# Attention and two MLPs: the product with V in plain float32, one head of a pair in each half of the array's columns

**Profile.** The page is one execution under the profiler, slowest core; times in us unless marked ns, Lnnn a source line. Parts: engine busy times, 40 slices in busy tenths (PEclk is TensorE's granted clock), DMA queues, the critical chain, the costliest instruction groups (busy, mean ns, idle before and its releaser), DMA issues.

```text
span 1031.4 us, 22363 instructions
## 1 busy us (share of the span) xinstructions
PE 1002.6 (97%) x7120; PEld 947.6 (92%) x7120; DVE 595.3 (58%) x1473; ACT 499.8 (48%) x1093; POOL 540.6 (52%) x834
## 2 busy tenths in 40 slices
PE   4999999999999998999999999999999999999998
PEld 4999999999999988999999999999999988888886
DVE  5899999999999996552323232323233554344443
ACT  3777777777777776442323332323332433222231
POOL 4777777777777795864333333333347332332321
PEclk9899999999999999999999999999999999999999
DMA  3121212122121342000001010102012211111101
GB/s 92 42 68 46 73 46 66 57 80 79 48 66 46 105 124 74 1 25 24 24 24 31 18 36 9 44 2 76 0 37 84 90 50 51 42 43 49 41 31 31
DMA packets 56409, 50.88 MB, mean 49 GB/s; under 512 B 15152, under 2 KB 47920, under 8 KB 56368
## 3 DMA queue, kind: packets, MB, share of 16 engines
q1 hardware_dynamic: 42608, 36.19, 12.0%
q10 hardware_dynamic: 13760, 14.16, 4.1%
HBM read 36.18 MB, written 14.16 MB: 49 GB/s over the span
## 4 chain that ended last, share of the span: by engine, by line
PE 93%; DVE 3%; issue 2%; ACT 2%; POOL 0%; DMA 0%; ACTq 0%; DVEq 0%; SPq 0%; POOLq 0%
PE rows_ps L1142 19%; PE bank_d L1092 12%; PE rows_ps L1197 10%; PE rows_ps L1108 9%; PE turn_a L1161 5%; PE turn_b L1161 5%; PE bank_d L1161 5%; PE bank_c L1161 5%; PE bank_d L1219 5%; PE bank_c L1219 5%; PE turn_a L1070 4%; PE bank_c L1058 4%; PE turn_b L1074 2%; DVE probs L642 2%; PE turn_a L1207 1%
## 5 line engine op out<-in xcount | busy, mean ns | idle before, releaser
L404 POOL TENSOR_TENSOR act_l<-gate,act_h 128x288 fp32r<-128x288 f32 x128 | 103.3, 807 | 225.3 <-ACT act_h L924 225.3
L704 DVE TENSOR_TENSOR gate<-rows_ps,half_relu 128x288 f32<-128x288 f32 x128 | 58.6, 458 | 265.3 <-ACT half_relu L920 265.3
L1142 PE MATMUL rows_ps<-x_h,wi_h 128*128 128x288 f32 x512 | 151.5, 296 | 0.5 <-issue 0.5
L1142 PE MATMUL rows_ps<-x_h,wi_l 128*128 128x288 f32 x512 | 151.2, 295 | 0.0
L1142 PE MATMUL rows_ps<-x_l,wi_h 128*128 128x288 f32 x512 | 150.5, 294 | 0.0
L445 POOL TENSOR_SCALAR probs<-probs,row_inv 128x576 f32<-128x576 f32 x144 | 108.0, 750 | 62.8 <-DVE row_inv L655 62.4
L924 ACT ACTIVATE act_h<-gate 128x288 fp32r<-128x288 f32 x128 | 57.0, 445 | 153.8 <-PE bank_d L1161 89.9
L1108 PE MATMUL rows_ps<-k_t,q_t 128*128 128x288 f32 x640 | 114.9, 306 | 7.8 <-DVE probs L642 6.8
L920 ACT ACTIVATE half_relu<-rows_ps,halves 128x288 f32<-128x288 f32 x128 | 64.1, 501 | 119.9 <-PE rows_ps L1142 119.6
L636 DVE TENSOR_REDUCE row_max<-rows_ps 128x1 f32<-128x576 f32 x144 | 108.6, 754 | 20.4 <-PE rows_ps L1108 17.6
L1092 PE MATMUL bank_d<-p_h,v_h 128*128 128x256 f32 (+1 forms) x400 | 117.9, 295 | 1.5 <-ACT x_sb L862 0.4
(11 more groups left out here) (154 smaller groups left out, 2688.5 us busy)
## 6 DMA issues: line engine op xcount, KB each, us to landing
stage<-in_moe_w_in SPq DMA_DIRECT2D x24, 256.0 KB, 2.8
x_raw<-x_scratch SPq DMA_DIRECT2D x8, 576.0 KB, 3.9
x_scratch<-x_sb ACTq DMA_DIRECT2D x8, 576.0 KB, 3.1
q_raw<-in_q SPq DMA_DIRECT2D x16, 256.0 KB, 2.8
k_raw<-in_k SPq DMA_DIRECT2D x16, 256.0 KB, 3.0
v_raw<-in_v SPq DMA_DIRECT2D x16, 256.0 KB, 2.6
x_scratch<-x_sb ACTq DMA_DIRECT2D x32, 128.0 KB, 1.8
wo_raw<-in_moe_w_out SPq DMA_DIRECT2D x8, 512.0 KB, 4.1
```

Of the source, the lines that this page charges most:

```text
L404: pool.tensor_tensor(dst, src, rounded.bitcast(F32), ALU.subtract).then_inc(done, 1)
L1142: ins = pe.matmul(rows_ps[:, 0, m % 2, 0:CH], w[:, t, P * f:P * f + P], x[:, e, t, :], start=(i == 0), stop=(i == len(jobs) - 1))
```

**Timings so far.**

- median time: 1031.84 us
- profiled execution: span: 1031.4 us
- TensorE products busy: 1002.6 us (97%), 7120 products
- TensorE weight loads busy: 947.6 us (92%)
- VectorE / ScalarE / GpSimd busy: 595.3 / 499.8 / 540.6 us
- chain that ended last: TensorE: 93% of the span
- DMA: 50.88 MB, 49 GB/s over the span

**Task.**

```python
def _attn_ref(q, k, v, tau):
    scale = 1.0 / np.sqrt(q.shape[-1])
    scores = scale * np.matmul(q, k.transpose(0, 1, 3, 2))
    thresh = np.max(scores, axis=-1, keepdims=True) - tau
    scores = np.where(scores >= thresh, scores, -1000000000.0)
    scores = scores - np.max(scores, axis=-1, keepdims=True)
    attn = np.exp(scores)
    attn = attn / (np.sum(attn, axis=-1, keepdims=True) + 1e-09)
    return np.matmul(attn, v).astype(np.float32)
...
    x = np.ascontiguousarray(attn_out.transpose(0, 2, 1, 3)).reshape(B * S, H * D)
    x = _moe_ref(x=x, **moe_kwargs)
    return _moe2_ref(x=x, **moe2_kwargs)
```

**Patch.** V is no longer split. `v_raw` has a buffer for each pair of two, and the turned probabilities are copied as plain float32 (`p_t`): blocks 0 to 2 by ScalarE, blocks 3 and 4 by VectorE. A pair is weighed in two groups, one of 256 query rows of each head and one of 320, which takes in the remainder tile. For each block of keys there are two products, one for each head, with 64 columns of V as weights; the first writes partitions 0 to 63 of the bank and the second 64 to 127. The products of a group are spread over three slots, behind the score of the slot. Two stores of x a pair replace three.

```diff
-    FIRST_PART = [8, 8, 8, 9, 9]
+    WEIGH_AT = {3: (0, 0, 0, 2), 4: (1, 0, 2, 4), 5: (2, 0, 4, 5), 8: (0, 1, 0, 2), 0: (1, 1, 2, 4), 1: (2, 1, 4, 5)}
...
-        v_h = place(att, "v_h", [P, 2, NB, 2 * D], F32R)
-        v_l = place(att, "v_l", [P, 2, NB, 2 * D], F32R)
...
+        v_raw = place(att, "v_raw", [P, 2, 2, NB, D])
...
-        p_h = place(att, "p_h", [P, 2, NB, 2 * P], F32R)
-        p_l = place(att, "p_l", [P, 2, NB, 2 * P], F32R)
+        p_t = [place(att, "p_t0", [P, 2, NB, 2 * P]), place(att, "p_t1", [P, 2, NB, WIDE])]
...
-            def split_v(d, e, h):
...
-                hi(v_h[:, e, :, cols], v_raw[:, h, :, :], v_split)
...
-                lo(v_l[:, e, :, cols], v_raw[:, h, :, :], v_h[:, e, :, cols], v_split)
...
-            def lo_turned(d, m, u):
...
+            def copy_b(d, m):
+                need(dve, x_summed, 2 * GROUPS, d, summed_before(m))
+                need(dve, turned, 2 * BODY, d, 2 * m + 2)
+                dve.tensor_copy(p_at(m, 3, NB), turned_as(m, turn_b, 2)).then_inc(b_copied, 1)
...
-            def hi_turned(d, m):
...
+            def copy_a(d, m):
+                need(act, x_summed, 2 * GROUPS, d, summed_before(m))
                 need(act, turned, 2 * BODY, d, 2 * m + 1)
...
+                act.activation(p_at(m, 0, 3), turned_as(m, turn_a, 3), ACT.Copy).then_inc(a_copied, 1)
...
-            def weigh(d, m, part):
...
-                jobs = [(b, v, p) for b in range(NB) for v, p in ((v_h, p_h), (v_l, p_h), (v_h, p_l))]
...
-                    ins = pe.matmul(x_bank[:, at:at + n], v[:, e, b, :], p[:, r, b, 0:n],
-                                    start=(i == 0), stop=(i == len(jobs) - 1))
...
+            def weigh(d, m, g, b0, b1):
+
+                pair = m // TILES
+                e = pair % 2
+                if b0 == 0:
+                    need(pe, a_copied, BODY, d, m + 1)
+                    need(pe, b_copied, BODY, d, m + 1)
+                    need(pe, v_loaded[e], 32, d, 32 * (pair // 2 + 1))
+                    need(pe, x_copied, 2 * GROUPS, d, GROUPS * pair + g)
+                n = WIDE if g else 2 * P
+                for b in range(b0, b1):
+                    for h in range(2):
+                        ins = pe.matmul(x_bank[D * h:D * (h + 1), 0:n], v_raw[:, e, h, b, :], p_t[g][:, h, b, :],
+                                        start=(b == 0), stop=(b == NB - 1))
+                if b1 == NB:
+                    ins.then_inc(x_summed, 1)
...
             def slot(d, m):
...
                 if tile_lives(d, m - 4):
                     turn(d, m - 4)
...
                 if tile_lives(d, m):
                     score(d, m)
...
+                if (m - SUM_LAG) % TILES in WEIGH_AT:
+                    ago, g, b0, b1 = WEIGH_AT[(m - SUM_LAG) % TILES]
+                    if tile_lives(d, m - SUM_LAG - ago):
+                        weigh(d, m - SUM_LAG - ago, g, b0, b1)
                 if lives(d, 0, 1, BODIES1) and m % TILES in UNIT_AT:
                     turn_qk(d, m // TILES + 1, UNIT_AT[m % TILES])
```

More of the change, by code:

```diff
@@ L38, in attention_mlp_mlp @@
     ORDER = [(0, 0), (0, 1), (1, 0), (1, 1), (0, 2), (0, 3), (1, 2), (1, 3), (2, 0)]
-    HALF_OF = [(0, 0), (0, P), (1, 0), (1, P), (2, 0), (2, P), (3, 0), (3, P), (4, 0)]
-    HALVES = 5
+    GROUP_OF = [0, 0, 0, 0, 1, 1, 1, 1, 1]
+    GROUPS = 2
+    WIDE = 2 * P + REM
     RING = 3
@@ L103, in attention_mlp_mlp @@
         k_raw = place(att, "k_raw", [P, 2, NB, D])
-        v_raw = place(att, "v_raw", [P, 2, NB, D])
         q_s = place(att, "q_s", [P, 2, 2, NB, 3, D], F32R)
         k_s = place(att, "k_s", [P, 2, 2, NB, 2, D], F32R)
-        v_h = place(att, "v_h", [P, 2, NB, 2 * D], F32R)
-        v_l = place(att, "v_l", [P, 2, NB, 2 * D], F32R)
         q_t = place(att, "q_t", [P, 2, 2, 2, FULL * P + P], F32R)
         k_t = place(att, "k_t", [P, 2, 2, S], F32R)
+        v_raw = place(att, "v_raw", [P, 2, 2, NB, D])
+        x_sb = place(att, "x_sb", [P, 2, WIDE])
+        place(att, "gap_p", [P, 1600])
         probs = place(att, "probs", [P, 3, PW])
-        p_h = place(att, "p_h", [P, 2, NB, 2 * P], F32R)
-        p_l = place(att, "p_l", [P, 2, NB, 2 * P], F32R)
-        x_sb = place(att, "x_sb", [P, 2, 2 * P])
+        p_t = [place(att, "p_t0", [P, 2, NB, 2 * P]), place(att, "p_t1", [P, 2, NB, WIDE])]
         row_max = place(att, "row_max", [P, BODY])
@@ L181, in attention_mlp_mlp @@
         tau_loaded, tau_made = sem("tau_loaded"), sem("tau_made")
-        q_loaded, k_loaded, v_loaded = sem("q_loaded"), sem("k_loaded"), sem("v_loaded")
+        q_loaded, k_loaded = sem("q_loaded"), sem("k_loaded")
+        v_loaded = [sem("v_loaded0"), sem("v_loaded1")]
         q_repeated = sem("q_repeated")
-        q_split, k_split, v_split = sem("q_split"), sem("k_split"), sem("v_split")
+        q_split, k_split = sem("q_split"), sem("k_split")
         qk_turned, qk_copied = sem("qk_turned"), sem("qk_copied")
@@ L187, in attention_mlp_mlp @@
         exped, masked, eps_added, inverted = sem("exped"), sem("masked"), sem("eps_added"), sem("inverted")
-        normed, turned, hi_done, lo_done = sem("normed"), sem("turned"), sem("hi_done"), sem("lo_done")
-        half_summed, x_copied = sem("half_summed"), sem("x_copied")
+        normed, turned, a_copied, b_copied = sem("normed"), sem("turned"), sem("a_copied"), sem("b_copied")
+        x_summed, x_copied = sem("x_summed"), sem("x_copied")
         x_stored = [sem("x_stored0"), sem("x_stored1")]
@@ L248, in load_rows, with load_v @@
                              src[p, :, FULL * P:S, :].rearrange("h p d -> p h d")).then_inc(loaded, 16)
+            def load_v(d, e):
+                need(sp, x_summed, 2 * GROUPS, d, GROUPS * e)
+                load_rows(v_raw[:, e, :, :, :], v_p, d * 2 + e, v_loaded[e])
             def load_body(d):
@@ L256, in load_body @@
                     load_rows(k_raw, k_p, p, k_loaded)
-                    need(sp, v_split, 8, d, 4 * e)
-                    load_rows(v_raw, v_p, p, v_loaded)
+                    if e == 1:
+                        load_v(d, 0)
+                    elif not isinstance(d, int):
+                        load_v(d - 1, 1)
             sp.wait_ge(pads_zeroed, PADS)
@@ L285, in _ @@
             load_wo(0)
+            load_v(BODIES1 - 1, 1)
             def load_x(d, e):
                 for r in range(2):
-                    need(sp, x_stored[r], 96, d, 16 + 96)
+                    need(sp, x_stored[r], 64, d, 16 + 64)
                 sp.dma_start(x_raw[:, :, :],
@@ L353, in tile3_lives, with p_at, turned_as, summed_before @@
             return lives(d, t, FULL, TILES3)
[L355 to L362, removed]
+        def p_at(m, b0, b1):
+            h, t = ORDER[m % TILES]
+            if h == 2:
+                return p_t[1][:, :, b0:b1, 2 * P:WIDE].rearrange("p h b n -> p b h n")
+            return p_t[t // 2][:, h, b0:b1, t % 2 * P:t % 2 * P + P]
+        def turned_as(m, bank, n):
+            if ORDER[m % TILES][0] == 2:
+                return bank[:, 0:n * P].rearrange("p (b h n) -> p b h n", b=n, h=2)
+            return bank[:, 0:n * P].rearrange("p (b n) -> p b n", b=n)
+        def summed_before(m):
+            return GROUPS * (m // TILES) + GROUP_OF[m % TILES] + 1
         ATT_TAIL = 9
+        SUM_LAG = 5
         def is_first(d, e):
@@ L424, in split_k @@
                 lo(k_s[:, e, h, :, 1, :], k_raw[:, h, :, :], k_s[:, e, h, :, 0, :], k_split)
-            def split_v(d, e, h):
-                cols = slice(D * h, D * h + D)
-                need(pool, v_loaded, 64, d, 32 * (e + 1))
-                need(pool, half_summed, 2 * HALVES, d, HALVES * (e - 1))
-                hi(v_h[:, e, :, cols], v_raw[:, h, :, :], v_split)
-                need(pool, v_split, 8, d, 4 * e + 2 * h + 1)
-                lo(v_l[:, e, :, cols], v_raw[:, h, :, :], v_h[:, e, :, cols], v_split)
             def threshold(d, m):
@@ L477, in body @@
                                 w1_piece(W1_SLOTS.index(m + BODY))
[L478 to L483, removed]
                         if isinstance(d, int) and d == 0 and e == 1 and j in (3, 5):
@@ L489, in _ @@
             pool.wait_ge(k_split, 8)
-            pool.wait_ge(v_split, 4)
             with pool.Fori(1, BODIES1) as d:
@@ L510, in lo_wo @@
                 if f == 1:
-                    pool.wait_ge(half_summed, HALVES * PAIRS)
+                    pool.wait_ge(x_summed, GROUPS * PAIRS + GROUPS)
                     for r in range(2):
-                        pool.wait_ge(x_stored[r], 16 + 16 * 3 * BODIES1)
+                        pool.wait_ge(x_stored[r], 16 + 16 * 2 * BODIES1)
                 pool.wait_ge(wo_hi, f + 1)
@@ L595, in _ @@
         def _(dve):
-            for raw in (q_raw, k_raw, v_raw):
+            for raw in (q_raw, k_raw):
                 dve.memset(raw[:, :, :, :], 0.0).then_inc(pads_zeroed, 1)
+            dve.memset(v_raw[:, :, :, :, :], 0.0).then_inc(pads_zeroed, 1)
```

(84 more changed lines are left out.)

**Effect.** Slower: a run takes 2.3% more time than it did.

The changed kernel takes 1055.05 us (1054.79 to 1056.46, four runs) against 1031.78 us for the kernel before, a ratio of 1.0226, 95% interval 1.0212 to 1.0241. The profiled execution has a span of 1053.0 us.

A forecast was written before the change was run, and what follows sets the result against it. TensorE was taken to bound the attention stage: 3.7 us a pair saved, less 0.3 us for new waits, gives 16 x 3.4 us, 54 us off 1031.8 us: 977 us, with 955 to 1050 us eight times in ten.

The forecast's parts named there:

- The price of the products: Attention weighing on TensorE: ten float32 products of 256 columns and ten of 320, four passes each, 5.3 us a pair overlapped.
- the overlap of the two heads: Attention weighing: two heads' products use different column halves and run at the same time, 5.3 instead of 10.6 us a pair.
- The saving: Attention on TensorE: 75 split products, at most 9.0 us, replaced by 5.3 us of float32 products, saving 3.7 us a pair.
- the 0.3 us a pair "for new waits": Attention slots without weighing: they become shorter than VectorE's, so about 0.3 us a pair of the saving is given back.
- VectorE's remaining work: VectorE's attention tile: from 2.46 us, two subtractions go and one copy of 256 columns comes, leaving some 1.9 us.
- The rival that was named: Attention weighing: column halves run in turn, 10.6 us replace 9.0 us, kernel ends near 1050 us; slower was given 0.27.
- The MLPs were untouched: MLP stages behind attention: the change does not touch them, so no time is gained or lost there.

**Why the prediction was wrong.**

The forecast was 977 us, because cheaper products shorten the engine that bounds the stage. The kernel takes 1055 us: TensorE's work did shrink, but the shortest slot is set by a chain of waits, and the new place of the weighing and one late load made the stage longer than before.

- **The price of the products was right, and so was the overlap of the two heads.** Forecast were 5.3 us a pair with the heads at the same time, against at most 9.0 before. The ten blocks of a pair, with a product for each head, take 5 x 0.43 + 5 x 0.54 = 4.85 us. When the products were ordered head by head, so that neighbours shared a half of the columns, four products of 256 columns took 1.87 instead of 1.01 us and the kernel 1107.9 us. The Trainium skill, "TensorEngine Tiling (Array Packing)", section Key Properties, says that tiles run independently; the trace agrees, with the halved time.
- **The saving was forecast too large.** The sum had no term for going over from 128-column products to 64-column ones and back. Each of the six phases of a pair costs 0.15 us beyond its products, and by estimate 0.13 us more in the score ahead of it: 6.5 us a pair in all. The same section of the Trainium skill has it that a change of tiling mode drains the engine; that fits, but no row here shows the draining itself. Of the 3.7 us forecast, TensorE's busy time fell by 1.3 us a pair (23.3 to 22.0). The part of this that is neither products nor change-over was not traced.
- **The step that failed is the 0.3 us a pair "for new waits".** TensorE's waiting rose by 2.1 us a pair, from 0.45 to 2.56 us, more than its work fell, and a pair went from 23.59 to 24.59 us. The prediction let the stage get as short as TensorE's work, and took VectorE's remaining work, some 1.9 us, for the shortest slot. The shortest slot is a chain across two engines: the score of a tile waits for the mask two tiles back, that mask stands in VectorE's program behind the next maximum, and the maximum waits for the score before. In the run with the weighing moved ahead of the score that is 0.84 us from score to maximum, 0.68 to mask, 0.87 to the next score, 2.39 us, and its slots without weighing take 2.35 to 2.39 us. Nine such slots, one of them longer for its eight score products, are over 22 us a pair, where the forecast needed 20.4. Before, VectorE's two subtractions and TensorE's products filled most of this time; only one slot of a pair was bound by the chain, at 2.28 us, its score products taking 0.70 instead of 0.80 us.
- **The main cause of the slowdown is where the weighing was put, and the second a load.** The prediction read the diff for its products and passed over both. The change puts the weighing behind the score, in front of the next turns; ScalarE's copy of the turned block, the exponential queued behind it and VectorE's mask come late for it. With the weighing put back between the turns and the score alone, the kernel took 1039.15 us, 1.6% less. The last pair's V load, which now waits for an earlier pair's weighing, held up the weight pieces behind it in the load queue: GpSimd waited 5.79 us, everything behind it too, and the clock fell. With that load queued later alone the kernel took 1046.39 us, 0.9% less. With both it took 1033.03 us, 1.0003 (0.9991 to 1.0016) of the kernel before, so the two make up the whole loss.
- **Why nothing was won even then.** The weighing is bunched: slots with two blocks are bound by TensorE at up to 2.94 us (3.47 with the eight score products), and the light ones stay at some 2.38 us and cannot make up for it. With the same work spread as 1, 1, 1, 2 and 2, 1, 2 blocks, on top of both repairs, the kernel took 1018.98 us, 1.3% less than before the change. With four fifths of the products left out of the changed kernel a pair still took 22.64 us. So the floor, not the price of the products, bounds what cheaper weighing can give: about 1 us a pair (22.64 against 23.59 us).
- **The rival that was named had the time by luck.** It gave 1050 us for the case that the halves run in turn (by its own terms, 1.6 us more a pair, 1057 us). The measured time lies between the two, but the halves do not run in turn.
- **The MLPs were untouched, as said**: 621.5 us before and 621.0 us after.

**What to carry to other kernels.**

When the fullest engine of a pipelined loop gets cheaper work, first look for the shortest turn of the loop through all engines: follow a tile from the wait that opens its slot to the same wait of the next one, and give slots no time under it. Work on an in-order engine has a place as well as a price; what it stands in front of decides whom it makes wait, and a cheaper piece that is bunched in some slots is paid in full there and not earned in the others. When a buffer loses its staging copy, its load inherits the consumer's wait, and everything behind it in the same queue inherits it too.

**What the runs showed of the hardware that was not expected.**

- A plain float32 product of 64 weight columns costs four times its columns: head by head, four products of 320 columns took 2.29 us (280.05 to 282.34 us) and two 1.22 us (287.00 to 288.22 us), so 0.535 us each. The granted clock there was 1.00, the 2.4 GHz level, at which 4 x 320 columns are 0.533 us. That agrees with the four passes that the Trainium skill, "FP8 and Floating Point Precision", section TensorE Precision Notes, lists for true FP32. Two heads in the two halves of the columns take 0.54 us for both, so the overlap is complete.
- A phase of 64-column products between 128-column ones costs 0.15 us beyond its products up to the start of what follows, alike for one and two blocks (0.58 and 1.01 us with 256 columns, 0.69 and 1.23 us with 320). The four score products ahead of one took 0.70 us, where four take some 0.57 us by the 1.15 us of eight before the change.
- A stall costs more than its length. TensorE waited 4.71 us, to 387.30 us, and was busy 0.59 us of the 4 us from 382 us on; between 386 and 391.5 us the granted clock was 0.50, the 1.2 GHz level, and the eight recorded instructions of two blocks that began in that stretch took 1.65 us instead of 1.01. The windows of the changed kernel:

```profile
382.00:386.00 4.00, 0.59 (x4) 0.35 (x4) 0.35 (x1) 0.84 (x2) 1.35 (x2) 0.90 0.89 241
386.00:391.50 5.50, 4.20 (x17) 3.41 (x19) 2.17 (x7) 1.61 (x3) 3.19 (x6) 0.50 0.17 61
```
